# Attention and two MLPs: q and k laid out transposed by the host, attention products in unsplit float32

## The edit

The host hands over q and k as pairs of heads with the head dimension ahead of the sequence, and v as pairs of heads side by side. The kernel drops the transposes of k and q, their splits, the splits of the probabilities and of v, and the GpSimd copies of keys that go with the next tile; it loads a window of up to 256 transposed keys per tile instead. Scores and values are one float32 product each where there were three of float32r. The transposed probabilities are copied from PSUM by VectorE. For the 18 early pairs x is copied by ScalarE (`copy_early_x`) and split by GpSimd (`split_early_x`); for the later pairs ScalarE and VectorE split it as before. The probabilities have three buffers instead of two, the early pairs' values stand in another bank, and the order of VectorE, of the loads of weights and of the loads of v is changed.

```diff
-            def load_tile(i):
...
+            def load_queries_and_keys(i):
                 b_, t = tile_of(i)
                 if i >= 2:
+                    sp.wait_ge(s_ready, 2 * KD * (i - 1))
+                sp.dma_start(q_in[:, i % 2], q[b_].rearrange("g p s -> p g s")[:, :, P * t:P * t + P]
+                             ).then_inc(qk_in[i % 2], 16)
+                for c0, k0, n in key_window(t):
+                    sp.dma_start(k_in[:, i % 2, :, c0:c0 + n], k[b_].rearrange("g p s -> p g s")[:, :, k0:k0 + n]
+                                 ).then_inc(qk_in[i % 2], 16)
...
-            def split_v(j):
...
-            def move_keys(j):
...
+            def split_early_x(j):
+
+                i, hp = divmod(j, KD)
+                hi = xT_hi[:, hp, i * P:(i + 1) * P]
+                pool.wait_ge(x_copied, 2 * j + 2)
+                pool.tensor_scalar(hi, x_all[:, j % 2], 1.0, 1.0, ALU.mult, ALU.mult).then_inc(early_x_hi, 1)
+                pool.wait_ge(early_x_hi, j + 1)
+                pool.tensor_tensor(xT_lo[:, hp, i * P:(i + 1) * P], x_all[:, j % 2], hi.bitcast(F32), ALU.subtract
+                                   ).then_inc(early_x_done, 1)
...
-            def transpose_qk(j):
...
-                    for i, (q_part, k_part) in enumerate(((0, 0), (0, 1), (1, 0))):
-                        keys = kq[r, hp, k_part, c:2].rearrange("p a b -> p (a b)")
-                        mm = pe.matmul(dst, kq[r, hp, q_part, 2], keys, start=i == 0, stop=i == 2)
-                    mm.then_inc(s_ready, 1)
...
+                    pe.matmul(ps[:, bank_set(j) + h, c * P:W], q_in[r, i % 2, hp], k_in[r, i % 2, hp, c * P:],
+                              start=True, stop=True).then_inc(s_ready, 1)
...
-                    pe.matmul(dst, v_hi[:, s, half], pt_hi[:, s, c], start=half == half0(j), stop=False)
-                    pe.matmul(dst, v_lo[:, s, half], pt_hi[:, s, c], start=False, stop=False)
-                    mm = pe.matmul(dst, v_hi[:, s, half], pt_lo[:, s, c], start=False, stop=half == 1)
+                    mm = pe.matmul(dst, v_in[:, i % 2, half, hp * P:(hp + 1) * P],
+                                   pt_all[:, j % 2, 2 * half * P:2 * (half + 1) * P],
+                                   start=half == half0(j), stop=half == 1)
...
-            def split_qk(j):
...
-            def split_p(j):
...
+            def copy_early_x(j):
+                act.wait_ge(o_ready, j + 1)
                 if j >= 2:
+                    act.wait_ge(early_x_done, j - 1)
+                for h in range(2):
+                    r = slice(h * D, (h + 1) * D)
+                    act.activation(x_all[r, j % 2], ps[r, o_bank(j), h * P:(h + 1) * P], ACT.Copy
+                                   ).then_inc(x_copied, 1)
...
-            def low_qk(j):
...
-            def low_p(j):
-                dve.wait_ge(pt_hi_done, j + 1)
+            def copy_p(j):
+                dve.wait_ge(pT_ready, j + 1)
+                if j >= 2:
+                    dve.wait_ge(o_ready, j - 1)
                 c = slice(half0(j) * 2 * P, 4 * P)
+                dve.tensor_copy(pt_all[:, j % 2, c], ps[:, bank_set(j) + 1, c]).then_inc(pt_copied, 1)
...
-                low_qk(0)
-                for s in range(1, AHEAD + 4):
...
+                for s in range(AHEAD + 2):
+                    if s < AHEAD:
+                        negated_scores(s)
+                    if 0 <= s - 2:
+                        copy_p(s - 2)
+                    if s < AHEAD:
+                        inverse_sums(s)
```

More of the change, by code:

```diff
@@ L33, in attention_mlp_mlp @@
 def attention_mlp_mlp(nc, q, k, v, n_global, n_local, w_in1, w_out1, w_in2, w_out2, a, b, out):
-    B, H, S, D = q.shape
+    B, KD, _, S = q.shape
     DM, DF = w_in1.shape
+    H, D = 2 * KD, P // 2
     T = B * S
@@ L38, in attention_mlp_mlp @@
     NT = T // P
-    KD = DM // P
     NF = DF // P
@@ L51, in attention_mlp_mlp @@
     OTHER_TILES_DONE = 24
-    assert D * 2 == P and H * D == DM and NGLOB + REACH == P and FIRST == NF
+    assert H * D == DM and NGLOB + REACH == P and FIRST == NF
     SLOPES = [2.0 ** (-8.0 * (h + 1) / H) for h in range(H)]
@@ L61, in bank_set, with o_bank @@
         return 2 * (j % 4) if j < AHEAD else 6
-    def before(j):
-        return (None if j < 4 else j - 4) if j < AHEAD else j - 1
+    def o_bank(j):
+        return bank_set(j) if j < AHEAD else 7
     def late(n, attend):
@@ L77, in half0 @@
         return 0 if tile_of(j // KD)[1] else 1
-    def moves(j):
-        return sum(1 - half0(m) for m in range(j + 1))
     with ExitStack() as ctx:
@@ L129, in attention_mlp_mlp @@
         table = cut(0, H, 2, W)
[L130 to L134, removed]
+        q_in = cut(4096, 2, KD * P).rearrange("p b (g t) -> p b g t", g=KD)
+        k_in = cut(5120, 2, KD * W).rearrange("p b (g t) -> p b g t", g=KD)
+        v_in = cut(7168, 2, 2, 512)
+        prob = cut(9216, 3, 2, W)
+        h_act = cut(10752, 2, 512)
+        pt_all = cut(11776, 2, 512)
+        x_all = cut(12800, 2, P)
         tmp = [w_raw[:, NF - 1 - i // 2, i % 2 * 512:(i % 2 + 1) * 512].rearrange("p (k w) -> p k w", k=2)
@@ L181, in attention_mlp_mlp @@
         rinv_done = sem("rinv_done")
+        x_copied = sem("x_copied")
+        early_x_hi = sem("early_x_hi")
+        early_x_done = sem("early_x_done")
         x_hi_done = sem("x_hi_done")
@@ L210, in attention_mlp_mlp @@
         G = {n: sem("g_" + n) for n in (
-            "kv_in", "q_in", "kT", "kT_copied", "qT", "qT_copied", "base", "chain", "s",
+            "kv_in", "q_in", "base", "chain", "s",
             "logits", "exp", "pT", "pT_copied", "o", "normed", "xT", "x_hi")}
         block = ctx.enter_context(nc.Block())
[L216 to L220, removed]
         def window(t):
@@ L225, in window, with key_window, load_values @@
             return [(0, 0, 0, NGLOB), (0, NGLOB, P * t - REACH, REACH)] + own if t else own
+        def key_window(t):
+            return [(0, 0, NGLOB), (NGLOB, P * t - REACH, REACH + P)] if t else [(P, 0, P)]
         def fills(i):
-            return 2 * (i // 2 + 1), sum(len(window(tile_of(m)[1])) for m in range(i % 2, i + 1, 2))
+            same_slot = [tile_of(m)[1] for m in range(i % 2, i + 1, 2)]
+            return sum(1 + len(key_window(t)) for t in same_slot), sum(len(window(t)) for t in same_slot)
         @block.sync
         def _(sp):
-            def load_tile(i):
+            def load_queries_and_keys(i):
                 b_, t = tile_of(i)
                 if i >= 2:
[L237 to L241, removed]
+                    sp.wait_ge(s_ready, 2 * KD * (i - 1))
[4 more added lines that the diff above has]
+                                 ).then_inc(qk_in[i % 2], 16)
+            def load_values(i):
+                b_, t = tile_of(i)
                 if i >= 2:
-                    sp.wait_ge(v_lo_done, KD * (i - 1))
+                    sp.wait_ge(o_ready, KD * (i - 1))
                 for half, p0, k0, n in window(t):
-                    sp.dma_start(v_in[p0:p0 + n, i % 2, half].rearrange("p (h d) -> p h d", h=H),
-                                 heads(v, b_, None)[k0:k0 + n]).then_inc(v_in_s[i % 2], 16)
+                    sp.dma_start(v_in[p0:p0 + n, i % 2, half].rearrange("p (g c) -> p g c", g=KD),
+                                 v[b_].rearrange("g s c -> s g c")[k0:k0 + n]).then_inc(v_in_s[i % 2], 16)
             def load_weights(mlp, f):
@@ L257, in _ @@
             sp.dma_start(counts[:, 2:4], n_local.bitcast(I32).partition_broadcast(P)).then_inc(small_in, 16)
-            load_tile(0)
+            load_queries_and_keys(0)
+            load_values(0)
+            load_queries_and_keys(1)
+            load_values(1)
             sp.dma_start(rat_a, a.partition_broadcast(P)).then_inc(coef_in, 16)
             sp.dma_start(rat_b, b.partition_broadcast(P)).then_inc(coef_in, 16)
-            load_tile(1)
             load_weights(0, 0)
@@ L266, in _ @@
             with sp.If(fast > 0):
-                upto = {2: 2, 3: 3, 4: 4, 5: 3 * NF // 4, 6: NF}
+                upto = {2: 2, 3: 4, 4: 8, 5: 12, 6: NF}
                 loaded = 1
                 for i in range(2, NT):
-                    load_tile(i)
+                    load_queries_and_keys(i)
+                    if upto.get(i, NF) == NF and loaded < NF:
+                        sp.wait_ge(table_done, 2 * H)
                     for f in range(loaded, upto.get(i, NF)):
@@ L274, in _ @@
                     loaded = upto.get(i, NF)
+                    load_values(i)
             with sp.Else():
@@ L281, in _ @@
                     sp.wait_ge(v_in_s[i], 16 * fills(i)[1])
-                gk = cut(0, TPB, P)
+                gkT = cut(0, S)
                 gv = cut(768, TPB, P)
-                gq = cut(2304, P)
-                q8, k8, v8 = (x.rearrange("b (g two) s d -> (b g) s two d", two=2) for x in (q, k, v))
+                gqT = cut(2304, P)
+                q8, k8, v8 = (x.rearrange("b g x y -> (b g) x y") for x in (q, k, v))
```

(144 more changed lines are left out.)

66 lines of the change are left out of this document (14 added, 52 removed).

## What the kernel has to compute

```python
scores = q @ k.T / sqrt(D) + bias            # kept where key < n_global or 0 <= query - key < n_local
a = exp(scores - max); a = a / (sum(a) + 1e-9)
x = (a @ v).transpose(0, 2, 1, 3).reshape(B * S, H * D)
h = x @ w_in1;  x = maximum(0.01 * h, h) @ w_out1
h = x @ w_in2;  out = (P(h) / (Q(h) + 1e-6)) @ w_out2    # P cubic, Q quadratic in abs(h)
```

## Baseline

| | |
|---|---|
| time, median of 3 runs | 666.73 us (666.68 to 668.07) |
| span of the profiled execution | 666.6 us |
| TensorE busy | 636.8 us (96%) |
| GpSimd busy | 481.1 us (72%) |
| VectorE busy | 439.9 us (66%) |
| ScalarE busy | 366.4 us (55%) |
| granted TensorE clock | 0.9 or more of full speed in every slice |
| chain that ended last | TensorE 87%, GpSimd 7%, VectorE 2% |

### One profiled run, no edit

How to read it: one execution, slowest core, us unless ns; L and a number is a source line. 1 busy time by engine, 2 the same in 40 slices (tenths; PEclk the granted TensorE clock), 3 DMA queues, 4 the chain that set the end, 5 groups by cost and what they waited for, 6 DMA issues and landing times.

```text
span 666.6 us, 9696 instructions
## 1 busy us (share of the span) xinstructions
PE 636.8 (96%) x3128; PEld 518.4 (78%) x3128; DVE 439.9 (66%) x1012; ACT 366.4 (55%) x793; POOL 481.1 (72%) x646
## 2 busy tenths in 40 slices
PE   3777999999999999999999999999999999999996
PEld 2666778888788888887888888888888888888885
DVE  4888555555565555554322229988888888888885
ACT  2677444444465455443322227766676666776664
POOL 3898986778777777776776677777766677777652
PEclk9999999999999999999999999999999999999999
DMA  6536841120202020000333330000010000000001
GB/s 142 128 95 153 258 142 34 32 64 0 64 1 64 0 64 1 1 1 5 115 103 93 99 96 0 1 0 1 1 63 2 0 1 1 33 31 1 0 2 63
DMA packets 71865, 32.68 MB, mean 49 GB/s; under 512 B 49792, under 2 KB 66176, under 8 KB 71808
## 3 DMA queue, kind: packets, MB, share of 16 engines
q1 hardware_dynamic: 71808, 32.00, 17.2%
HBM read 28.84 MB, written 3.15 MB: 48 GB/s over the span
## 4 chain that ended last, share of the span: by engine, by line
PE 87%; POOL 7%; DVE 2%; issue 2%; ACT 1%; DMA 1%; DVEq 0%; SPq 0%; POOLq 0%
PE ps L546 39%; PE ps L515 39%; PE ps L460 3%; POOL arena L374 2%; PE ps L470 2%; POOL v_lo L339 2%; PE ps L481 1%; PE ps L482 1%; PE ps L483 1%; POOL v_hi L337 1%; POOL kq L382 1%; POOL arena L388 1%; DMA counts<-in_n_local_dram 1%; PE ps L446 0%; PE ps L447 0%
## 5 line engine op out<-in xcount | busy, mean ns | idle before, releaser
L515 PE MATMUL ps<-xT_hi,wi_hi 128*128 128x512 f32 x384 | 152.8, 398 | 1.2 <-issue 0.9
L515 PE MATMUL ps<-xT_hi,wi_lo 128*128 128x512 f32 x384 | 150.2, 391 | 0.0
L515 PE MATMUL ps<-xT_lo,wi_hi 128*128 128x512 f32 x384 | 149.7, 390 | 0.0
L355 POOL TENSOR_TENSOR wi_lo<-w_raw,wi_hi 128x512 fp32r<-128x512 f32 x96 | 124.4, 1296 | 8.0
L365 POOL TENSOR_TENSOR wo_lo<-w_raw,wo_hi 128x512 fp32r<-128x512 f32 x96 | 124.2, 1294 | 8.0
L350 POOL TENSOR_SCALAR wi_hi<-w_raw 128x512 fp32r<-128x512 f32 x96 | 59.3, 618 | 51.4 <-PE ps L515 51.4
L363 POOL TENSOR_SCALAR wo_hi<-w_raw 128x512 fp32r<-128x512 f32 x96 | 59.8, 623 | 46.4 <-PE ps L546 46.4
L928 DVE TENSOR_TENSOR g_lo<-ps,g_hi 128x512 fp32r<-128x512 f32 x96 | 65.9, 687 | 32.9 <-ACT g_hi L730 32.6
L730 ACT ACTIVATE g_hi<-ps 128x512 fp32r<-128x512 f32 x96 | 57.8, 602 | 51.9 <-DVE ps L922 44.1
L515 PEld LDWEIGHTS ps<-xT_hi,wi_hi 128*128 128x128 f32 x384 | 72.2, 188 | 14.8 <-issue 1.6
L515 PEld LDWEIGHTS ps<-xT_lo,wi_hi 128*128 128x128 f32 x384 | 72.2, 188 | 14.3
(11 more groups left out here) (77 smaller groups left out, 1213.2 us busy)
## 6 DMA issues: line engine op xcount, KB each, us to landing
w_raw<-in_moe_w_in_dram SPq DMA_DIRECT2D x32, 256.0 KB, 3.1
w_raw<-in_moe_w_out_dram SPq DMA_DIRECT2D x32, 256.0 KB, 3.7
arena<-in_q_dram SPq DMA_DIRECT2D x12, 256.0 KB, 2.9
arena<-in_k_dram SPq DMA_DIRECT2D x12, 256.0 KB, 3.6
arena<-in_v_dram SPq DMA_DIRECT2D x12, 256.0 KB, 3.7
out_dram<-arena SPq DMA_DIRECT2D x12, 256.0 KB, 2.1
arena<-in_v_dram SPq DMA_DIRECT2D x10, 192.0 KB, 3.1
arena<-in_v_dram SPq DMA_DIRECT2D x10, 64.0 KB, 1.9
```

The source lines that it names most:

```text
L355: pool.tensor_tensor(wi_lo[:, n % 2], w_raw[:, n % NF, 0:512], wi_hi[:, n % 2].bitcast(F32), ALU.subtract).then_inc(wi_lo_done, 1)
L515: mm = pe.matmul(dst, ws[:, n % 2, w], xs[:, kd, tok], start=i == 0, stop=i == 3 * KD - 1)
```

## Measured

The kernel now needs 1.3% more time.

The changed kernel takes 676.04 us (675.97 to 676.17), the kernel before 667.4 us beside it: a ratio of 1.0127, with a 95% interval of 1.0110 to 1.0144. It is 1.3% slower, about 8.5 us. The execution that was profiled after has a span of 674.2 us, 7.6 us more than the 666.6 us of the one before; in every run here an execution's time lies about 1.8 us above its span.

A forecast was written before the change was run, and what follows sets the result against it. VectorE and GpSimd were taken as busiest in the early pairs (to about 69 us), TensorE as the bound from about 72 us. Early pairs -7 us plus later pairs +1.5 us gave about 661 us, range 652 to 669.

The forecast's parts named there:

- the gain of the early pairs: 18 early pairs, up to about 69 us: 0.4 us per pair of VectorE's 0.99 us comes back, about 7 us saved.
- the new wait of the inverse sums and the split of x on GpSimd: Early pairs: two of the reasons to book only 0.4 us of the 0.99 us per pair; neither was given its own size.
- TensorE starts the MLP that much earlier and idles nowhere after: After the early pairs: the reason given for calling the sign of the about 7 us gain certain.
- the threaded pairs: 30 later pairs between MLP products, TensorE-bound: at most 0.24 us more per pair, about 0.05 likely; 1.5 us loss booked.
- a float32 product of 256 columns: Later pairs on TensorE: one unsplit product was estimated to cost as much as four rounded ones, 0.47 us.
- the break-even: Later pairs: cost per float32 product at which four equal the dropped work, (1.42 + 0.22) / 4 = 0.41 us.
- about 0.05 us more was booked: Later pairs: extra time per pair if the last products wait less; over 30 pairs 1.5 us of loss.
- The way to the other side: TensorE-bound stretch: float32 products at 0.55 us add 17 us, early pairs return 7: 676 us; chance of slower 0.19.

## Looking back

### Why the prediction was wrong

The prediction said 661 us and faster; 676.04 us and slower by 1.3% was measured. The main cause: the change also made the software pipeline of the 18 early pairs one pair deeper, with the transposes of the probabilities two pairs behind the scores instead of one, and the values three instead of two. With that depth alone undone the kernel took 668.9 us, a ratio of 1.0021 to the kernel before where the changed kernel has 1.0127: 7.1 of the 8.5 us.

The step that failed is the gain of the early pairs: VectorE loses 0.99 us of work per early pair, and "I take 0.4 us of it, so 18 x 0.4 = about 7 us, certain in sign". VectorE did lose the work, from 17.64 to 11.48 us of the 20 us from 40 us on. But a pair did not take 2.84 - 0.4 us; it took 3.11 us. In the time that was freed VectorE now waits for scores, 14.1 us in the first 75 us. The deeper pipeline meets a fixed number of buffers: there are four sets of PSUM banks, the scores of a pair need the set of the pair four back, and that set is free only when ScalarE has copied its x. In the deeper order ScalarE copies it behind the exponentials of the pair just ahead, so scores, maximum, exponentials and copy became a loop of one pair. With the early values moved to the other head's bank, so that half of the scores leave the loop, a pair took 2.81 us.

The prediction named the new wait of the inverse sums and the split of x on GpSimd as reasons to take less than 0.99 us, but read them only as a discount. It did not compare how far each engine runs behind the scores, which stands in the diff in the loop bounds and in the indices (s - 2 where the scores were at s - 1; s - 2 where they are now at s).

The second miss is "TensorE starts the MLP that much earlier and idles nowhere after". The drain of the pipeline was not in the sum at all. The last early pair was scaled at 66.44 us (65.02 before), and from there to the second hidden product it took 10.57 us where it had taken 4.47 us. One more pair had to drain, its x passed over ScalarE and then GpSimd, and GpSimd's split of the weights for the second hidden product stood behind that x in its queue. TensorE idled 3.51 us, then ran at the lower clock level, and the next 24 products took 8.44 us; with the gap filled by products that nothing uses they took 5.66 us. The shorter pipeline alone brought the 10.57 us down to 8.13 us, the earlier split of the weights alone to 6.69 us. With both, the same way took 4.28 us and the kernel 665.4 us, under the kernel before.

What was right: the threaded pairs. The prediction took a float32 product of 256 columns as 0.47 us and the break-even as 0.41 us. It is about 0.43 us: products of 512 columns follow each other every 0.23 us; one starts at 306.36 us, then come the two value products, then one whose record (0.58 us from 307.27) begins while the values still run, and the next starts at 307.69 us. So the two values stand between 306.36 + 0.23 = 306.59 us and 307.69 - 0.23 = 307.46 us, 0.87 / 2 = 0.435. A step of TensorE, kernel before and changed kernel:

```profile
292.84 0.76 PE L460 MATMUL ps<-kq 64*128 64x256 f32 x6
...
300.62 0.76 PE L460 MATMUL ps<-kq 64*128 64x256 f32 x6
```

```profile
300.67 0.85 PE L425 MATMUL ps<-arena 64*128 64x256 f32 x4
...
308.48 0.85 PE L425 MATMUL ps<-arena 64*128 64x256 f32 x4
```

From scores to scores that is 7.78 us before and 7.81 us after. The step shown is a short one of the kernel before: over the seven steps up to the scores at 261.52 us it took 7.83 us on average, and the changed kernel, over the seven up to 269.41 us, 7.82 us. So a step hardly changed, where about 0.05 us more was booked. Over all threaded pairs the stage became 1.95 us shorter, not 1.5 us longer. Most of this lies in six steps: four steps of TensorE, with pairs whose key tile is only 128 wide, took 0.2 to 0.5 us less each (GpSimd's splits of w_in, one per step, start at 118.12, 125.76, 132.91, 140.10 and 147.28 us before and at 127.71, 134.87, 141.83, 148.80 and 155.73 us after: 29.16 against 28.02 us), and two steps at the end of the first token block took 15.15 us where they had taken 15.82 us. The Trainium skill ("FP8 and Floating Point Precision", section "TensorE Precision Notes") has true float32 take four passes of the array. This case is close to it: 0.435 us against 0.118 us for a rounded product of the same width (six in 0.71 us in the kernel before) is 3.7.

The way to the other side that the prediction named, float32 products at 0.55 us each, would have given 676 us, the time measured, but it is not what happened: the products cost 0.43 us, and the slower time came from waits ahead of that stage.

Even at its best here the early stretch gave little. With the shorter pipeline 18 pairs took 49.5 to 50.0 us (51.48 before), 1.5 to 2 us less instead of 7. The pace, 2.8 us, is then set by a chain through scaling, transposes, copy and the next inverse sums, and not by VectorE's work.

Left open: two single parts were not tried by themselves, x split by ScalarE and VectorE for the early pairs as in the kernel before, and VectorE's copy of the probabilities put behind the inverse sums. How much of the 7.1 us is the slower pace, the longer drain and the lower clock is known from one profiled execution each only, and these differ by up to 2.7 us where the program is the same (see the last section).

### What to carry to other kernels

When work is taken off a full engine in a software pipeline, do not multiply the saving by the count: write down, for each engine, how many items it runs behind the first stage, and follow the ring of buffers once around. A stage more can need a buffer more, or the release of the oldest buffer becomes a loop; here one stage less was tried, another buffer was not. Then add the drain: the time from the last item to the first instruction of the next phase is paid once, but in full by the engine that sets the end, with all that stands behind the last item in each queue.

### What the runs showed of the hardware that was not expected

The idle gap and the clock. A gap of TensorE of 3.51 us was followed by the lower clock level in the changed kernel (0.53, then 0.50) and one of 3.52 us in the run with the shorter pipeline (0.56 in the window from 72 us); with the early values in the other bank a gap of 3.52 us was followed by 1.00. The length of the gap alone does not say whether the clock falls. The end of the program says the same: behind a gap of 1.94 us the last products of the changed kernel start 0.23 us apart, and with the first gap filled by unused products, behind a gap of 1.91 us, they start 0.43 us apart from 670.08 us on. What else decides it is not settled.

Slow products at the start. TensorE's first products took nearly twice as long as the same products later, with the granted clock printed as 1.00. In the changed kernel the scores of a pair changed between these two:

```profile
28.41 1.23 PE L425 MATMUL ps<-arena 64*128 64x256 f32 x4 [0.96 <-ACT arena L627]
...
32.29 0.70 PE L425 MATMUL ps<-arena 64*128 64x256 f32 x4 [0.75 <-ACT arena L627]
```

In the run that fills the gap behind the early pairs with unused products, whose program is the same up to there, they changed later (L629 is the copy of x there):

```profile
33.40 1.22 PE L425 MATMUL ps<-arena 64*128 64x256 f32 x4 [0.75 <-ACT arena L629]
...
38.13 0.70 PE L425 MATMUL ps<-arena 64*128 64x256 f32 x4 [0.75 <-ACT arena L629]
```

That, and 1.1 us in the landing of the counts at the start (first use at 4.26 us in the changed kernel, at 5.38 us in this run), moves the scaling of the last early pair by up to 2.7 us between executions of the same early program (66.44 and 69.12 us). It is a large part of why the earlier split of the weights, which saved 5.5 us in its own stretch, showed 2.5 us in the whole time, and why stretches were compared here beside the medians.
